# Thresholded attention and two MLPs: 64-row last value tile, idle products, and the order of work at two boundaries

## What was changed

Four things change. The last tile of the value product contracts over the 64 partitions that hold real keys (`0:D`) instead of 128. The identity products run in steps 0 to 17 instead of 0 to 15, and two instead of one in each step from 5 on. In the second MLP the first up of a chunk goes ahead of down(g - 2), as everywhere else, where it went behind it. At steps 17 and 18 ScalarE does norm and exp ahead of the copies (p_hi, pv, x_hi), and VectorE does the row maximum ahead of the sum of the last front group.

```diff
             for side in range(2):
                 c = slice(side * w // 2, (side + 1) * w // 2)
-                mm = pe.matmul(bank[sides[side], c], v[:, NJ - 1, :], moving[:, NJ - 1, c], start=False, stop=True)
+                mm = pe.matmul(bank[sides[side], c], v[0:D, NJ - 1, :], moving[0:D, NJ - 1, c], start=False, stop=True)
...
                     pe_scores(pe, n + 1)
                     if n - 3 in GROUP_AT:
                         pe_pv(pe, GROUP_AT[n - 3])
-                    if n < FRONT:
-                        pe_idle(pe, 6 if n == 0 else 3 if n < 5 else 1)
+                    pe_idle(pe, 6 if n == 0 else 3 if n < 5 else 2)
                     continue
...
             for g in range(1, GROUPS2):
-                if g % NG == 0:
-                    pe_down2(pe, g - 2)
                 pe_up2(pe, g)
-                if g >= 2 and g % NG != 0:
+                if g >= 2:
                     pe_down2(pe, g - 2)
...
                 if n < FRONT + 3:
-                    if n == FRONT + 1:
-                        act_p_hi(act, n - 2)
-                    if n == FRONT + 2:
-                        act_pv(act, GROUP_AT[n - 3])
-                        act_x_hi_first(act, X_HI_FIRST[n])
                     if n - 1 >= FRONT:
                         act_norm(act, n - 1)
                     if n >= 0:
                         act_exp(act, n)
-                    if 2 <= n != FRONT + 1:
+                    if 2 <= n < FRONT + 2:
                         act_p_hi(act, n - 2)
-                    if n < FRONT + 2 and n - 3 in GROUP_AT:
+                    if n - 3 in GROUP_AT:
                         act_pv(act, GROUP_AT[n - 3])
-                    if n < FRONT + 2 and n in X_HI_FIRST:
+                    if n in X_HI_FIRST:
                         act_x_hi_first(act, X_HI_FIRST[n])
+                    if n == FRONT + 2:
+                        act_p_hi(act, n - 2)
...
-                if n == FRONT + 2:
-                    dve_pv(dve, H - 1)
                 if 0 <= n < N:
                     dve_max(dve, n)
-                if n == FRONT + 2:
-                    dve_x_lo_first(dve, KT - 1)
-                if n - 4 in GROUP_AT and GROUP_AT[n - 4] < H - 1:
-                    dve_pv(dve, GROUP_AT[n - 4])
+                for late in (1, 0):
+                    g = GROUP_AT.get(n - 3 - late)
+                    if g is not None and g < H and (g < H - 1) == (late == 1):
+                        dve_pv(dve, g)
...
-                if X_HI_FIRST.get(n - 1, KT - 1) < KT - 1:
-                    dve_x_lo_first(dve, X_HI_FIRST[n - 1])
+                for late in (1, 0):
+                    if n - late in X_HI_FIRST and (X_HI_FIRST[n - late] < KT - 1) == (late == 1):
+                        dve_x_lo_first(dve, X_HI_FIRST[n - late])
```

## What the kernel has to compute

```python
# q, k, v: (4, 8, 576, 64) f32; tau = 0.02
scores = matmul(q, k^T) / 8
thresh = max(scores, -1) - tau
scores = where(scores >= thresh, scores, -1e9)
attn   = exp(scores - max(scores));  attn = attn / (sum(attn) + 1e-9)
x      = matmul(attn, v)             # heads merged: 2304 x 512
h = x @ w_in;   x = (h * sigmoid(1.702 * h)) @ w_out          # 512 -> 2048 -> 512
h = x @ w_in2;  out = (h * tanh(softplus(h))) @ w_out2        # softplus(h) = h where h > 20
```

## Baseline

| | |
|---|---|
| time, median of 3 | 1124.54 us (1124.41 to 1124.97) |
| profiled execution: time, span | 1124.41 us, 1122.6 us |
| busy: PE, ACT, DVE, POOL | 1097.2 (98%), 703.9 (63%), 667.6 (59%), 262.6 us (23%) |
| chain that ended last | PE 87%, ACT 5%, DVE 4%, issue 2%, POOL 1% |
| PE clock granted | 9 tenths or more of full speed in all 40 slices |
| 40 to 60 us, busy of 20: PE, DVE, ACT, POOL | 15.02, 18.31, 16.30, 13.41 us |
| exponential, L503 ACT, mean | 739 ns |
| row maximum, L527 DVE, mean | 747 ns |

### Profiler output for the unedited kernel

One profiled execution on the slowest core, in us unless ns is written; L12 is line 12 of the kernel. 1 busy time (PEld: TensorE's weight loads), 2 busy tenths in 40 slices (PEclk: granted clock), 3 DMA queues, 4 the chain that ended last, 5 costly groups with the idle time before them and its releaser, 6 DMA issues.

```text
span 1122.6 us, 19670 instructions
## 1 busy us (share of the span) xinstructions
PE 1097.2 (98%) x7740; PEld 1000.3 (89%) x7740; DVE 667.6 (59%) x1239; ACT 703.9 (63%) x939; POOL 262.6 (23%) x446
## 2 busy tenths in 40 slices
PE   8899999999999999999999999999999999999998
PEld 6577888898899998999988999998989998898997
DVE  5977777676767676777675434773544435254333
ACT  4788877767777677777775222584664447465453
POOL 3667753333334333343330000000000000000000
PEclk9999999999999999999999999999999999999999
DMA  4654442232223322332320105310000000000000
GB/s 124 185 156 145 128 128 79 62 94 76 83 89 87 90 82 64 93 109 69 90 74 13 41 20 186 124 57 29 29 29 1 30 28 29 29 29 29 1 29 29
DMA packets 61180, 80.45 MB, mean 72 GB/s; under 512 B 6560, under 2 KB 46496, under 8 KB 61088
## 3 DMA queue, kind: packets, MB, share of 16 engines
q1 hardware_dynamic: 61088, 79.19, 23.1%
HBM read 65.54 MB, written 13.63 MB: 71 GB/s over the span
## 4 chain that ended last, share of the span: by engine, by line
PE 87%; ACT 5%; DVE 4%; issue 2%; POOL 1%; DMA 0%; SPq 0%; ACTq 0%; DVEq 0%; POOLq 0%
PE ps_s L714 18%; PE ps_r L599 16%; PE ps_r L619 14%; PE ps_r L737 12%; PE ps_t L477 7%; PE ps_t L737 6%; PE ps_s L459 5%; PE ps_t L493 5%; PE ps_t L619 4%; ACT e_buf L503 2%; DVE e_buf L534 1%; PE ps_t L599 1%; PE ps_t L496 1%; DVE neg_max L527 1%; ACT e_buf L510 1%
## 5 line engine op out<-in xcount | busy, mean ns | idle before, releaser
L534 DVE SCALAR_TENSOR_TENSOR e_buf<-ps_s,neg_thr,e_buf 128x576 f32<-128x576 f32 x144 | 117.6, 817 | 88.0 <-ACT e_buf L503 82.0
L599 PE MATMUL ps_r<-x_hi,wi_lo 128*128 128x256 f32 x544 | 157.8, 290 | 1.2 <-DVE x_lo L672 1.2
L599 PE MATMUL ps_r<-x_lo,wi_hi 128*128 128x256 f32 x544 | 153.6, 282 | 0.0
L599 PE MATMUL ps_r<-x_hi,wi_hi 128*128 128x256 f32 x544 | 153.6, 282 | 0.0
L781 DVE COPY hidden<-ps_s 128x768 f32<-128x768 f32 x48 | 45.8, 956 | 164.8 <-PE ps_s L714 164.8
L515 ACT COPY pt<-ps_t 128x640 f32<-128x640 f32 x144 | 100.0, 695 | 62.6 <-PE ps_t L477 60.5
L810 ACT ACTIVATE m_lo_raw<-m_lo_raw 128x1536 f32<-128x1536 f32 x24 | 35.7, 1488 | 163.9 <-DVE m_lo_raw L788 163.9
L619 PE MATMUL ps_r<-g_hi,wo_lo 128*128 128x256 f32 x464 | 135.4, 292 | 0.0
L565 POOL TENSOR_SCALAR neg_thr<-neg_max,tau_sb 128x1 f32<-128x1 f32 x144 | 69.8, 485 | 266.4 <-DVE neg_max L527 266.4
L619 PE MATMUL ps_r<-g_hi,wo_hi 128*128 128x256 f32 x464 | 131.0, 282 | 0.0
L619 PE MATMUL ps_r<-g_lo,wo_hi 128*128 128x256 f32 x464 | 130.9, 282 | 0.0
(11 more groups left out here) (103 smaller groups left out, 2691.2 us busy)
## 6 DMA issues: line engine op xcount, KB each, us to landing
k_ll_raw<-in_k SPq DMA_DIRECT2D x64, 288.0 KB, 2.8
v_raw<-in_v SPq DMA_DIRECT2D x64, 160.0 KB, 2.7
wi_lo_raw<-in_moe_w_in SPq DMA_DIRECT2D x16, 512.0 KB, 3.8
wo_lo_raw<-in_moe_w_out SPq DMA_DIRECT2D x16, 512.0 KB, 4.1
q_raw<-in_q SPq DMA_DIRECT2D x32, 192.0 KB, 3.0
x_scratch<-y_acc SPq DMA_DIRECT2D x9, 512.0 KB, 3.2
x_lo_raw<-x_scratch SPq DMA_DIRECT2D x6, 768.0 KB, 4.7
out_rows<-rows_out SPq DMA_DIRECT2D x18, 256.0 KB, 2.1
```

The costliest lines, as they stand in the source:

```text
L534: dve.scalar_tensor_tensor(out=e, in0=scores(n), scalar=neg_thr[:, c], in1=e, op0=ALU.is_le, op1=ALU.mult, accum_out=row_sum[:, c]).then_i ...
L599: mm = pe.matmul(bank[:, part * CH:(part + 1) * CH], wi[w][:, k, f * P:(f + 1) * P], x[:, k, :], start=t == 0, stop=t == 3 * KT - 1)
```

## A guess before measuring

The prediction took the tensor engine to bound the kernel after the first 60 us. Its terms, 3.5 + 1.9 + 0.4 + 2.5, summed to 8.3 us slower, so 1132.8 us, with a range of 1126.5 to 1139 us.

## Timing with the edit

Slower: a run takes 1.1% more time than it did.

The changed kernel takes 1136.93 us (median of 4, 1136.31 to 1137.47) against 1124.76 us (1124.41 to 1125.66) measured beside it: ratio 1.0107, 95% interval 1.009 to 1.0125, so 12.2 us slower. The profiled execution has a span of 1134.6 us, 12.0 us more than before, at a granted clock of 1.0 in both. TensorE's busy share is 98% again, and its busy time grew by 13.1 us (3.0 of it are the identity products, which alone bring it to 1100.2 us): since the ends of matmuls are modelled, a busy share doesn't tell work from gaps that lie inside them.

The account below looks back on a forecast made before the run.

Parts of the forecast that it names:

- The value tile: Last value tile over 64 rows: one more tile-shape change per group would cost 5 us, taken half as likely: +2.5 us.
- The chunk boundaries: Second MLP, up ahead of the second down product: tensor engine waits 0.7 us for the split at five boundaries, +3.5 us.
- The first MLP piece: Start of first MLP: one more row maximum and exponential ahead of the copy, transposed tile copied later, +1.9 us.
- The identity products: 15 more idle products, under 3.7 us in all; VectorE is the busier engine from 40 to 60 us: +0.4 us.
- The other side: Shorter contraction halves the 0.32 us of four short records in each of 64 groups, some -10 us: 1120 us; faster 0.08.

## Review

### Why the prediction of slower was right, and which term was too small

The main cause of the slowdown is the 64-row contraction of the last value tile. Alone it took 6.1 of the 12.2 us. It gives each value product one more change of the tile shape on TensorE (128x64 to 64x64 and then to 128x128), and one more such change costs 0.15 us: the product takes 1.65 instead of 1.50 us, and there are 56 products in the stage that TensorE bounds. That adds 8.2 us, less 1.7 us of waits that it fills. With yet another change in each product (the 64-row tile moved in between the full tiles) the product took 1.80 us and the kernel 7.5 us more again; with 128 rows in that same place it took 1.50 us and the kernel stayed at 1124.55 us.

Point by point:

- **Direction and size.** I forecast 1132.8 us, 8.3 us slower, with a range to 1139. Measured: 1136.93 us, 12.2 us slower. The direction was right, and so were the places where the time goes; the sum was 3.9 us short, 3.6 of it in one term.
- **The value tile, +2.5 us forecast, 6.1 measured.** This is the step that failed. The four short records at the end of a product took 0.09 us more than their columns account for; I read this as the price of one change of shape, got some 5 us for 64 products, and took half, as I held one more such change for half likely. The change came in every product, so the halving was the larger error. 64 times 0.09 is 5.8 us and not 5; that this lies near the measured 6.1 is luck, since price and count are both off. The price is 0.15 us: the surplus shows only what lies behind the short records (0.37 us with a change behind them, 0.28 us without one), while the added change cost 0.10 us ahead of them, where the weights of the new shape were no longer loaded under the products of the old one, and 0.05 us behind their start. The count is 56 products where TensorE sets the time, not 64, and 1.7 of the 8.2 us, about a fifth, fill waits of the next transposes for VectorE. The Trainium skill, "TensorEngine Tiling (Array Packing)", Key Properties, says that a change of tiling mode drains TensorE while a change of tile within a mode doesn't. The runs agree as far as they show it: between the full tiles the short tile costs 0.30 us with its two further changes of shape (1.80 against 1.50 us) and nothing without them (1.50 us).
- **The chunk boundaries, +3.5 us forecast, 3.9 measured.** Right in mechanism. I forecast that TensorE would wait 0.7 us at each of five boundaries of the second MLP, since the up product that now goes first needs the next chunk's split. My own figures (ready at 772.9, engine free at 772.3) give 0.6 us and a term of 3.0, so the written 3.5 came nearer by a slip. With that order alone the kernel took 1128.57 against 1124.72 us. The up product started 0.65 us after the one down product left ahead of it had issued. Another 0.12 us per boundary, which I had left out, is the restart: the record behind the first comes 0.29 us after it instead of 0.17.
- **The first MLP piece, +1.9 us forecast, 1.7 measured.** Right in size, in part by luck. With the order of ScalarE and VectorE alone changed, the kernel took 1126.41 against 1124.72 us, and the later start was kept to the end. I had charged 1.5 us for one row maximum and one exponential ahead of the copy that leads to x_lo, and 0.4 us for the transposed tile that is copied later. The trace has 1.2 us for the late tile, at which TensorE's last front value product waits, 0.9 us for the normalization and the exponential ahead of the copy, and 0.4 us given back on VectorE; the maximum ran beside the normalization.
- **The identity products, +0.4 us forecast.** Alone they moved the time by nothing measurable (ratio 0.9995, 0.9986 to 1.0005). They fill waits of TensorE in the first 60 us: its waits for ScalarE's copies fell from 6.3 to 3.9 us with them alone.
- **The other side, 1120 us,** wanted the shorter contraction to halve the last tile's time. Nothing halved: the products kept their columns, and the four records took 0.42 us instead of 0.37; one weight load took 130 ns instead of 137.

The parts alone add up to 6.1 + 3.9 + 1.7 = 11.7 us and 0.2 us for the identity products, against 12.2 us together, so they hardly act on each other. What the 0.15 us consists of inside the engine stays open: the traces show the late loads, not the drain itself.

### What to carry to other kernels

Here fewer contraction rows saved nothing on TensorE, since the columns stayed, and each change of the tile's shape that they brought cost as much as one of the short tile's two products of 160 columns (0.15 us against 0.14); zero rows in the operand were cheaper. When two operations of a saturated engine change places, set the ready time of what the earlier one needs against the time at which the engine now gets there: both stand in the trace of the kernel before. Don't halve a term for doubt when the same mechanism is already seen in the rows; give the doubt to the range.

### What the runs showed of the hardware

One more change of tile shape in a value product costs 0.15 us: with two, three and four changes, counted from the 128x128 products ahead of it to those behind, the product took 1.50, 1.65 and 1.80 us with 320 columns, and 1.23, 1.38 and 1.53 us with 256. Weight loads didn't run ahead across a change: 0.49 us of idle loading stood before the first load of 64x64, and load and product began together, while at the same place without a change the loads led by 0.27 us. The length of a weight load hardly hung on the rows: 130 ns for 64x64, 137 ns for 128x64. After a wait of TensorE at a chunk boundary the second record came 0.28 or 0.29 us after the first instead of 0.17, at all five boundaries of the changed kernel and of the kernel with the boundary order alone.
